# Linear attention, a routed MoE and a dense block in one kernel: token numbers summed in PSUM instead of filed in memory, and the loads and the table work of the start in another order

**Profiler page.** The page is one execution under the profiler, slowest core; times in us unless marked ns, Lnnn a source line. Parts: engine busy times, 40 slices in busy tenths (PEclk is TensorE's granted clock), DMA queues, the critical chain, the costliest instruction groups (busy, mean ns, idle before and its releaser), DMA issues.

```text
span 542.0 us, 9236 instructions
## 1 busy us (share of the span) xinstructions
PE 509.1 (94%) x3340; PEld 444.6 (82%) x3340; DVE 306.2 (56%) x586; ACT 239.9 (44%) x431; POOL 101.3 (19%) x95
## 2 busy tenths in 40 slices
PE   4978887999999999999899999999999999999993
PEld 3857666999999999999778888888888888888882
DVE  2785866686877767867563534454343535444320
ACT  1323522665675665666643434353333435343220
POOL 3314332140430412403381000021000003000002
PEclk9997987999999999999999999999999999999997
DMA  8999941947638557476385232234322235200002
GB/s 299 306 213 350 274 174 36 341 136 281 205 134 299 190 185 261 162 259 231 113 143 91 79 119 114 77 117 128 145 77 77 79 119 192 78 1 0 1 0 77
DMA packets 20796, 83.51 MB, mean 154 GB/s; under 512 B 6334, under 2 KB 6590, under 8 KB 13600
## 3 DMA queue, kind: packets, MB, share of 16 engines
q1 hardware_dynamic: 16560, 76.04, 43.0%
q0 software_dynamic: 3248, 6.69, 3.3%
q10 hardware_dynamic: 960, 0.39, 0.3%
HBM read 78.00 MB, written 6.35 MB: 156 GB/s over the span
## 4 chain that ended last, share of the span: by engine, by line
PE 88%; DVE 4%; DMA 3%; issue 3%; POOL 1%; POOLq 0%; ACT 0%; DVEq 0%
PE up_ps L960 14%; PE up_ps L962 14%; PE up_ps L961 14%; PE acc_ps L967 10%; PE acc_ps L961 8%; PE acc_ps L960 8%; PE acc_ps L962 8%; PE acc_ps L968 5%; DMA tile_in<-qkv 2%; PE sc_ps L824 2%; PE y_ps L861 1%; PE tp_ps L954 1%; DMA ct<-consts 1%; PE y_ps L838 1%; PE st_ps L853 1%
## 5 line engine op out<-in xcount | busy, mean ns | idle before, releaser
L671 DVE TENSOR_TENSOR w_lo<-stage,w_hi 128x1024 fp32r<-128x1024 f32 x112 | 142.9, 1282 | 0.1
L504 ACT CAST w_hi<-stage 128x1024 fp32r<-128x1024 f32 x112 | 115.8, 1041 | 0.0
L803 DVE TENSOR_TENSOR act_out<-up_ps,act_out 128x512 f32<-128x512 f32 x48 | 33.2, 692 | 143.5 <-ACT act_out L576 143.5
L576 ACT ACTIVATE act_out<-up_ps 128x512 f32<-128x512 f32 x48 | 28.7, 598 | 159.7 <-PE up_ps L962 159.7
L967 PE MATMUL acc_ps<-h_two,w_hi 128*128 128x432 f32 x256 | 82.5, 374 | 0.0
L960 PE MATMUL up_ps<-mid_hi,w_lo 128*128 128x512 f32 x192 | 75.8, 395 | 2.3 <-issue 1.9
L962 PE MATMUL up_ps<-mid_hi,w_hi 128*128 128x512 f32 x192 | 75.7, 394 | 0.0
L961 PE MATMUL up_ps<-mid_lo,w_hi 128*128 128x512 f32 x192 | 75.7, 394 | 0.0
L961 PE MATMUL acc_ps<-w_lo,h_two 128*128 128x512 f32 x192 | 75.3, 392 | 0.0
L960 PE MATMUL acc_ps<-w_hi,h_two 128*128 128x512 f32 x192 | 74.9, 390 | 0.0
L960 PE MATMUL up_ps<-x_two,w_lo 128*128 128x216 f32 x256 | 72.0, 281 | 2.9 <-DVE x_two L748 2.9
(11 more groups left out here) (126 smaller groups left out, 706.7 us busy)
## 6 DMA issues: line engine op xcount, KB each, us to landing
stage<-experts SPq DMA_DIRECT2D x32, 1024.0 KB, 5.7
stage<-dense SPq DMA_DIRECT2D x24, 1024.0 KB, 4.8
tile_in<-qkv SPq DMA_DIRECT2D x24, 512.0 KB, 10.0
token_rows<-x_wt SPq DMA_DIRECT2D x12, 256.0 KB, 11.5
out_sb<-decay SPq DMA_DIRECT2D x4, 256.0 KB, 7.9
act_out<-decay SPq DMA_DIRECT2D x2, 256.0 KB, 7.1
rows<-token_rows,pick POOLq DMA_INDIRECT x18, 5.8
ct<-consts ACTq DMA_DIRECT2D x1, 240.5 KB, 5.9
```

The lines of the kernel that those rows point to most:

```text
L504: nc.scalar.copy(w_hi[:, ring, :, :], src).then_inc(hi_done, 1)
L576: nc.scalar.activation(act_out[:, g % 2, :], up_ps[:, g % 2, :], ACT.Sigmoid).then_inc(sig_done, 1)
L671: nc.vector.tensor_tensor(w_lo[:, ring, :, :], src, w_hi[:, ring, :, :].bitcast(F32), ALU.subtract).then_inc(lo_done, 1)
L803: nc.vector.tensor_tensor(act_out[:, g % 2, :], up_ps[:, g % 2, :], act_out[:, g % 2, :], ALU.mult).then_inc(silu_done, 1)
```

**Timings so far.**

- time, median of 3 runs: 546.56 us (545.24 to 546.64)
- profiled execution: 544.14 us
- its span: 542.0 us
- TensorE busy: 509.1 us (94%)
- VectorE busy: 306.2 us (56%)
- ScalarE busy: 239.9 us (44%)
- GpSimd busy: 101.3 us (19%)
- moved by DMA: 83.51 MB, mean 154 GB/s

**Reference program.**

```python
def attention(q, k, v):                 # B, H, S, D = 2, 8, 768, 64
    gamma = 1.0 - 2.0 ** (-5.0 - np.arange(H))
    for t in range(S):
        state = gamma[None, :, None, None] * state + np.einsum('bhd,bhe->bhde', k[:, :, t], v[:, :, t])
        y[:, :, t] = scale * np.einsum('bhd,bhde->bhe', q[:, :, t], state)

def moe(x, w_gate, w1, w2, capacity):   # 1536 tokens of 512; 8 experts, 512 -> 1024 -> 512; capacity 384
    logits = x @ w_gate
    expert_idx = np.argmax(logits, axis=1)
    gate_w = softmax(logits)[np.arange(N), expert_idx]
    # in order of tokens, each of the first `capacity` tokens of an expert is kept: disp[e, pos] = x[i]
    h = np.maximum(np.einsum('ecd,edf->ecf', disp, w1), 0.0)
    y = np.einsum('ecf,efd->ecd', h, w2)
    out[i] = gate_w[i] * y[expert_idx[i], pos[i]] if keep[i] else 0

def dense(x, w_in, w_out):              # 512 -> 2048 -> 512
    h = x @ w_in
    return (h * (1.0 / (1.0 + np.exp(-h)))) @ w_out

out = dense(moe(attention(q, k, v) as (1536, 512)))
```

**Change tried.** The table of token numbers in memory is gone. For each tile GpSimd builds two small matrices (the place within 128, and the expert and the place's 128-block with the token number in two parts), TensorE multiplies them and adds all tiles up in a PSUM bank, and VectorE turns the sums into a table in SBUF: once after tile 8 for the first gather, once at the end for the others. One decay tile is loaded, and GpSimd multiplies it by a step for the other five. The constants come in two parts; tile 0's q and k are first, tile 1's q and k come ahead of the second part of the constants, of the decays and of tile 1's k and v. Fewer weight loads stand between the tiles. The first pass waits for the number of passes alone; prefix sums, the table of passes and the sort of the output run on VectorE inside pass 0. An expert's last pass of 256 places starts at a multiple of 256, no longer so as to end at the count. In the dense layer the last four steps are done bank by bank, and the first two ups stand behind the expert loop. Cut to its core:

```diff
-    time = np.arange(SEQ).reshape(CHUNKS, 1, 1, PART)
-    by_head = gamma.reshape(DC, 2).T[None, :, :, None] ** (time + 1.0) / np.sqrt(HD)
-    full = np.broadcast_to(by_head[:, :, None], (CHUNKS, 2, HD, DC, PART))
-    return full.reshape(CHUNKS, PART, DM).astype(np.float32)
+    by_head = gamma.reshape(DC, 2).T[:, :, None] ** (np.arange(PART) + 1.0) / np.sqrt(HD)
+    return np.repeat(by_head, HD, axis=0).reshape(PART, DM).astype(np.float32)
...
-                for i, done in ((0, qk_in), (1, kv_in)):
-                    sp.dma_start(tile_in[:, t % LOADS, 2 * i:2 * i + 2, :].rearrange("p s n -> p (s n)"),
-                                 qkv[t, :, 2 * DM * i:2 * DM * (i + 1)]).then_inc(done[t % LOADS], 16)
-                if t < CHUNKS:
-                    sp.dma_start(decay_of(t), decay[t, :, :]).then_inc(decay_in[t], 16)
+                if t < EARLY:
+                    sp.dma_start(tile_in[:, t, 0:2, :].rearrange("p s n -> p (s n)"), qkv[t, :, 0:2 * DM]
+                                 ).then_inc(qk_in[t], 16)
+                    if t == 1:
+                        sp.dma_start(ct[:, C_BEFORE:], consts[:, C_BEFORE:]).then_inc(consts_in, 16)
+                        sp.dma_start(decay_of(0), decay).then_inc(decay_in, 16)
+                    sp.dma_start(tile_in[:, t, 2:4, :].rearrange("p s n -> p (s n)"), qkv[t, :, 2 * DM:4 * DM]
+                                 ).then_inc(tile_done[t], 16)
+                else:
+                    sp.dma_start(tile_in[:, t % LOADS, :, :].rearrange("p s n -> p (s n)"), qkv[t, :, :]
+                                 ).then_inc(tile_done[t % LOADS], 16)
...
-            def load_picks(row):
-                sp.dma_start(pick[:], expert_ids[bass.ds(row, WIDE), :].rearrange("(a p) o -> p (a o)", p=PART),
-                             allow_slow_non_contiguous=True).then_inc(picks_in, 16)
             for t in range(TILES):
+                if t == 1:
+                    sp.wait_ge(qk_in[0], 16)
                 load_tile(t)
+                if t == 2:
+                    sp.dma_start(columns_sb[:], columns).then_inc(columns_in, 16)
                 if t >= 6:
                     store_rows(t - 6)
-                if t in (5, 7, 9):
-                    u = (5, 7, 9).index(t)
-                    load_unit(u, experts[0, u, :, :])
-            for u in range(3, UNITS):
-                load_unit(u, experts[0, u, :, :])
+                if t in (4, 6):
+                    load_unit(t // 2 - 2, experts[0, t // 2 - 2, :, :])
             for t in range(TILES - 6, LATE):
                 store_rows(t)
-            sp.wait_ge(filed, 16 * LATE)
-            load_picks(0)
-            for t in range(LATE, TILES):
+            load_unit(2, experts[0, 2, :, :])
+            for t in range(LATE, TILES - 1):
                 store_rows(t)
-            sp.wait_ge(filed, 16 * TILES)
+            sp.wait_ge(rows_in[1], 16)
+            load_unit(3, experts[0, 3, :, :])
+            store_rows(TILES - 1)
             sp.wait_ge(table_done, 1)
...
-            def file_tokens(t):
+            def decay_table(c0):
+                if c0 == 1:
+                    pool.wait_ge(decay_in, 16)
+                step = ct[:, C_STEP + c0 * DC:C_STEP + (c0 + 1) * DC]
+                nc.gpsimd.tensor_tensor(decay_of(c0).rearrange("p (c n) -> p c n", c=DC),
+                                        decay_of(0).rearrange("p (c n) -> p c n", c=DC),
+                                        step.unsqueeze(2).to_broadcast([PART, DC, PART]), ALU.mult
+                                        ).then_inc(decay_done, 1)
+            def mark_places(t):
+                pool.wait_ge(routed, t + 1)
                 if t == 0:
-                    pool.wait_ge(no_ids_out, 16)
-                pool.wait_ge(routed, t + 1)
-                pool.indirect_dma_start(expert_ids, bass.IndirectOffsetOnAxis(ap=row_at[:, t:t + 1], axis=0),
-                                        token_u[:, t:t + 1], None).then_inc(filed, 16)
+                    pool.wait_ge(consts_in, 16)
+                    pool.wait_ge(columns_in, 16)
+                if t >= 2:
+                    pool.wait_ge(ids_done, t - 1)
+                at = pos[:, t:t + 1]
+                link(nc.gpsimd.tensor_scalar(part_of[:], at, -(PART - 1) / 2, 1 / PART, ALU.add, ALU.mult))
+                link(nc.gpsimd.tensor_scalar(rounded[:], part_of[:], ROUND, None, ALU.add))
+                nc.gpsimd.tensor_scalar(below[:], rounded[:], -ROUND, -float(PART), ALU.add, ALU.mult)
+                link(nc.gpsimd.tensor_scalar(whole[:], ct[:, C_PLACE:C_PLACE + TILES], rounded[:, 0:1], None,
+                                             ALU.is_equal))
+                pair = ct[:, C_PAIR + 2 * t:C_PAIR + 2 * t + 2]
+                link(nc.gpsimd.tensor_tensor(token_at[:], whole[:].unsqueeze(2).to_broadcast([PART, TILES, 2]),
+                                             pair.unsqueeze(1).to_broadcast([PART, TILES, 2]), ALU.mult))
+                nc.gpsimd.tensor_scalar(low_mark[:, t % 2, :], columns_sb[:, 0:PART], below[:, 0:1], at,
+                                        ALU.subtract, ALU.is_equal).then_inc(marked, 1)
+                shape = [PART, EXPERTS, 2 * TILES]
+                nc.gpsimd.tensor_tensor(by_expert[:, t % 2, :, :], onehot[:, t, :].unsqueeze(2).to_broadcast(shape),
+                                        token_at[:].rearrange("p a n -> p (a n)").unsqueeze(1).to_broadcast(shape),
+                                        ALU.mult).then_inc(marked, 1)
             for t in range(TILES):
+                if t == TILES - 1:
+                    mark_places(t - 3)
                 decay_values(t)
-                if t == 0:
-                    pool.wait_ge(no_ids_set, 1)
-                    pool.dma_start(expert_ids.rearrange("(p n) o -> p (n o)", p=PART), no_ids[:]
-                                   ).then_inc(no_ids_out, 16)
-                if t >= 3:
-                    file_tokens(t - 3)
+                if t < 3:
+                    for c0 in ((1, 2), (3,), (4, 5))[t]:
+                        decay_table(c0)
+                elif t < TILES - 1:
+                    mark_places(t - 3)
...
-            pool.wait_ge(picks_in, 16)
-            gather_rows(token_rows[0:PART * LATE, :], last_early)
+            pool.wait_ge(pick0_done, 1)
+            gather_rows(token_rows[0:PART * LATE, :], pick0, last_early)
             for t in range(LATE, TILES):
-                file_tokens(t)
+                mark_places(t)
             for i in range(4):
                 pool.wait_ge(rows_out[i], 16 * len(range(i, TILES, 4)))
-            pool.wait_ge(table_done, 1)
+            pool.wait_ge(class_done, 1)
             n_pass = pool.value_load(passes[0:1, 0:1], min_val=EXPERTS, max_val=PASSES - 1)
-            pool.sem_inc(mid_done, 2)
+            pool.sem_inc(mid_done, 2 + 2 * LATER)
             with pool.Fori(0, n_pass) as p:
-                pool.wait_ge(picks_in, 16 * p + 32)
-                pool.wait_ge(rowsT_done, p + 1)
+                pool.wait_ge(table_done, 1)
+                at = pool.value_load(table[0:1, bass.ds(p + 1, 1), 1], min_val=0, max_val=PLACES)
+                pool.wait_ge(id_table_done, 1)
+                pool.wait_ge(half_done, 2 * p + 2)
+                nc.gpsimd.tensor_copy(pick[:], id_table[:, bass.ds(at, WIDE // PART)]).then_inc(pick_copied, 1)
+                pool.wait_ge(pick_copied, p + 1)
                 pool.sem_inc(gather_turn, 1)
-                gather_rows(token_rows, last_row)
+                gather_rows(token_rows, pick, last_row)
...
-            act.dma_start(ct[:], consts).then_inc(consts_in, 16)
+            act.dma_start(ct[:, 0:C_BEFORE], consts[:, 0:C_BEFORE]).then_inc(masks_in, 16)
             act.dma_start(gate_w[:], w_gate.rearrange("(c p) e -> p c e", p=PART)).then_inc(gate_in, 16)
             act.dma_start(cap_i[:], capacity[0:1, 0:1].to_broadcast([PART, 1])).then_inc(gate_in, 16)
-            act.dma_start(columns_sb[:], columns).then_inc(columns_in, 16)
...
-                if TILES - AHEAD <= t < TILES - 1:
-                    split_hi(t - TILES + AHEAD, 16)
...
+                if TILES - 1 - AHEAD <= t < TILES - 1:
+                    split_hi(t - TILES + 1 + AHEAD, 16)
             copy_lT(TILES - 1)
             weigh_rows(TILES - 2)
             softmax_sum(TILES - 1)
             weigh_rows(TILES - 1)
-            split_hi(AHEAD - 1, 16)
-            act.wait_ge(table_done, 1)
+            act.wait_ge(class_done, 1)
             n_pass = act.value_load(passes[0:1, 0:1], min_val=EXPERTS, max_val=PASSES - 1)
...
+            def id_sums(n, out, sums):
+                parts = ids_ps.rearrange("p (a n) -> p a n", n=2)[:, 0:n, :]
+                link(nc.vector.tensor_scalar(sums, parts[:, :, 0], float(PART), float(ABSENT), ALU.mult, ALU.add))
+                return nc.vector.tensor_tensor(out, parts[:, :, 1], sums, ALU.add)
+            def first_picks():
```

(214 more changed lines are left out.)

156 lines of the change are left out of this document (67 added, 89 removed).

**After the run.** Faster: a run takes 1.4% less time than it did.

| | before | changed |
|---|---|---|
| time, median | 546.60 us (545.24 to 547.16) | 538.92 us (536.95 to 539.71) |
| span of the profiled execution | 542.0 us | 536.9 us |

The ratio is 0.9858, with a 95% interval of 0.9825 to 0.989: 7.7 us faster.

A forecast was written before the change was run, and what follows sets the result against it. TensorE waits for others up to 89 us (DMA full from 10 to 65 us), then is always busy; 546.56 - 9 (tiles) - 6 (to first up) + 2 (pass 0) - 3.5 (end) = 530 us, range 522 to 538.

The forecast's parts named there:

- the attention tiles: Start of the kernel: fewer bytes ahead of tile 11's load, 4.9 us a tile, tile 11 at 58.5 us: 9 us less.
- from the last tile to the first up: Tile 11 to the first pass's first up: vector chain gone, two splits ahead; 21.6 us become 15.5, 6 us less.
- the end: Behind TensorE's last product: banks finished one after another, only the last scatter left behind TensorE; 3.5 us less.
- the moved operations, in vector gaps of pass 0, cost back 2 us: First expert pass: vector operations moved into gaps of pass 0 add 2 us.
- the low clock at the start of the pass stays: First expert pass: the low clock of 90 to 95 us remains after the change.
- TensorE is busy all the time behind 89 us: After the start: TensorE waits for others up to 89 us and is busy all the time behind that.
- my case for a slower kernel: Attention tiles: POOL's small operations cost 5 us a tile, not 2.5; tile 11 near 80 us, time 549 us; slower 0.03.

**Why the prediction was wrong.**

The forecast was 530 us (522 to 538), made of 9 us less in the attention tiles, 6 less from the last tile to the first up, 2 more in the first expert pass and 3.5 less at the end. The kernel took 538.92 us: faster, but by 7.7 us instead of 16.6, and just outside the range.

**The main cause: the table of passes, moved into the first expert pass, came too late for two consumers.** It was finished 11.9 us behind the first up, where it had been finished 2.7 us ahead of it. The next pass's weights and the gather of its rows both need it. TensorE stood 5.9 us for the rows and then ran 5.4 us at half clock. From the first up to TensorE's transposes of gathered rows in the second pass it took 47.6 us, against 38.8 before. With the table put back ahead of the first up, and nothing else altered, this was 38.8 us again, and the time was 529.85 us, 0.9783 of the kernel before, where the changed kernel has 0.9858. With the table left in the pass but its two consumers freed from it, the time was 528.32 us (0.975). With only the weights freed it was 535.04 us (0.986), with only the gather freed 535.23 us (0.9874), both within the interval of the changed kernel. These four ran beside one set of runs of the kernel before, and between them the result is clear: freeing both takes 6.7 to 6.9 us less than freeing either. So the two waits lie side by side, and each hides most of the other; the chain of waits named only the gather. What either alone gains over the changed kernel is open: nothing by the ratios, 3.7 to 3.9 us by the times themselves, whose two sets differ by 4.5 us for the kernel before.

**The step that failed** was "the moved operations, in vector gaps of pass 0, cost back 2 us". I priced the vector time, and that was about right: freed of the two consumers, the pass with all that work in it took 37.7 us to those transposes, all at full clock, and the kernel before 38.8 us with 6.0 of them at half clock, which I estimate to be 35.8 at full clock, with half of the 6.0 lost. I did not ask who reads the result and when. From its first up to the last product the changed kernel took 7.3 us more, not 2. By the same estimate these are 8.3 us of stall (5.9 of waiting, 2.4 lost at half clock behind it) and 1.9 of moved work, less two gains that the forecast did not have, 1.3 and 1.5 us. The forecast said that the low clock at the start of the pass stays; it shrank from 6.0 to 3.4 us. And it said that TensorE is busy all the time behind 89 us; it had idled 1.88 us ahead of the dense layer's first up, which the change removed, and what follows the first pass became 1.5 us shorter.

**The attention tiles: right, a little too large.** The full DMA, and not TensorE, had set the start of the last tile. With fewer bytes ahead, and loads issued in another order, it fell from 67.5 to 60.0 us, 7.6 us instead of 9, and the last tiles came 4.68 us apart. No run separates the two. The first scores started at 5.5 us, where I had put 4.5. GpSimd's marks are seven operations a tile, not eight, and cost 2.9 us (25.29 to 28.18 us), not 2 to 2.5. The chain runs through GpSimd from 24 to 44 us, one tile per 5.3 us, but there GpSimd waited 0.5 to 2.0 us a tile for the load. The marks stayed below the 5 us a tile that my case for a slower kernel needed. That case was also summed wrongly: a last tile near 80 us instead of 58.5 is 21.5 us on 530, so 551 or 552 us and not 549.

**From the last tile to the first up: 1.5 us less, not 6.** This step failed too. I subtracted the vector chain that went away, as if it were still last. It was not. With the shorter vector chain, TensorE stood behind the product that needs GpSimd's marks of the last tile (done at 77.9 us), and then for 1.81 us until the first up, where its load of the number of passes and its branch stand in the program. The kernel before has no such product, and by their place in the program its load and branch fell into the 2.9 us in which TensorE waited for VectorE's split of the rows. That the vector chain had lost its place as the last one is shown by the run with the table back in front: with 4 us more of vector work the first up came 20.3 us behind the last tile's scores, instead of 20.1. That the 1.81 us are the load and the branch is read from the program and not shown by a run. So the move of the table bought almost nothing at this place and cost 8.8 us behind it.

**The end: right.** From the last product to the end of the span 5.8 us instead of 9.1, 3.3 us less where 3.5 was forecast. The forecast named three scatters; there are four, the third at 534.9 us. Finishing the four banks one after another lets three of them leave while TensorE still works, at 523.9, 526.6 and 529.5 us.

In the profiled executions the misses are 1.4, 4.5, 5.3 and 0.2 us. Together they are the 11.4 us between the 16.5 us of the sum and the 5.1 us by which the spans differ. The medians differ by 7.7 us; the traces, one of each, do not tell where the other 2.6 us lie.

**What to carry to other kernels.**

Before an operation is moved out of a critical stretch into a "gap", list everything that waits for its result, on every engine, and write down when each must be issued so that its transfer lands in time; the cost of a late small table is the latency of the transfers behind it. Before crediting the removal of a chain, look for the second longest one that ends at the same instruction: here it left 1.5 us of 6. Before the same stretch of two kernels is compared, look at the clock in both: 38.8 us in two of them held 6.0 and 3.4 us at half clock. When the chain of waits names one releaser, look for others that hang from the same event, and free them together: one alone may show little or nothing.

**What the runs showed of the hardware.**

A GpSimd operation on one column cost five times as much beside VectorE's weight splits. Timeline of the changed kernel, GpSimd then VectorE:

```profile
70.28 0.23 POOL L433 TENSOR_SCALAR rounded<-part_of 128x1 f32<-128x1 f32 x1
70.59 0.19 POOL L434 TENSOR_SCALAR below<-rounded 128x1 f32<-128x1 f32 x1
...
73.60 1.20 POOL L433 TENSOR_SCALAR rounded<-part_of 128x1 f32<-128x1 f32 x1
74.88 1.02 POOL L434 TENSOR_SCALAR below<-rounded 128x1 f32<-128x1 f32 x1
```

```profile
73.52 2.33 DVE L745 TENSOR_TENSOR w_lo<-stage,w_hi 128x1024 fp32r<-128x1024 f32 x2
```

The operations of 0.23 and 0.19 us took 1.20 and 1.02 us; the second ended at 75.9 us, where the two splits end. With the table ahead of the first up, the same two operations of the last tile ran before the splits began, and took 0.24 and 0.19 us. By the Trainium skill, SBUF — State Buffer, section "Who interferes with whom", a VectorE instruction with two SBUF inputs contends with a GpSimd instruction that reads SBUF, and the contention is an exclusive lock. The trace agrees: each one-column operation lasts about as long as one split (2.33 us for the two). These 1.8 us lie on the chain to the first up.

The clock made TensorE pay for a short wait a second time. From 96.2 to 101.6 us it had 0.27 us of products; from 101.6 to 107.0 us the granted clock was 0.50, and the transposes took 422 ns each where they take 273 later. The Trainium skill, TensorE: Matmul & The Clock Gate, part 1, has these two levels, 1.2 GHz idle and 2.4 GHz busy. The rows of this kernel show both.
